# The second pair of hidden slices computed by seven block products instead of eight, with the work that feeds them moved beside the first pair

**Profiler page.** One profiled execution on the slowest core, in us unless ns is written; L12 is line 12 of the kernel. 1 busy time (PEld: TensorE's weight loads), 2 busy tenths in 40 slices (PEclk: granted clock), 3 DMA queues, 4 the chain that ended last, 5 costly groups with the idle time before them and its releaser, 6 DMA issues.

```text
span 467.1 us, 8303 instructions
## 1 busy us (share of the span) xinstructions
PE 458.4 (98%) x3032; PEld 419.0 (90%) x3033; DVE 294.8 (63%) x532; ACT 228.6 (49%) x420; POOL 124.6 (27%) x139
## 2 busy tenths in 40 slices
PE   8999999999999999999999999999999999999994
PEld 4878879999999999999999899988998899889983
DVE  7469787757756665347956785698555754575231
ACT  7555464434444334337753555367545563555221
POOL 4553620060006930200323302340264112200004
PEclk9999999999999999999999999999999999999998
DMA  7999799261095324332050122022224220000003
GB/s 248 311 338 294 250 300 340 92 195 31 1 321 177 133 91 161 109 97 83 8 173 23 69 91 91 27 65 91 90 71 156 90 91 0 1 1 2 0 2 135
DMA packets 39864, 56.60 MB, mean 121 GB/s; under 512 B 2577, under 2 KB 26002, under 8 KB 39826
## 3 DMA queue, kind: packets, MB, share of 16 engines
q1 hardware_dynamic: 31362, 46.27, 29.5%
q0 software_dynamic: 1920, 6.29, 3.9%
q10 hardware_dynamic: 6544, 3.54, 2.5%
HBM read 49.41 MB, written 6.29 MB: 119 GB/s over the span
## 4 chain that ended last, share of the span: by engine, by line
PE 95%; DMA 2%; POOL 1%; DVE 1%; issue 0%; ACT 0%; POOLq 0%; DVEq 0%
PE ps L1540 9%; PE ps L1539 9%; PE ps L1541 9%; PE ps L1504 7%; PE ps L1503 7%; PE ps L1502 7%; PE ps L1396 6%; PE ps L1398 6%; PE ps L1397 6%; PE ps L1425 5%; PE ps L1427 5%; PE ps L1426 5%; PE ps L1262 2%; PE ps L1293 2%; PE ps L1289 1%; DMA rows<-x_scratch,ids 1%
## 5 line engine op out<-in xcount | busy, mean ns | idle before, releaser
L1540 PE MATMUL ps<-w_lo,h_hi 128*128 128x512 f32 x192 | 74.9, 390 | 0.0
L1539 PE MATMUL ps<-w_hi,h_hi 128*128 128x512 f32 x192 | 74.8, 390 | 0.0
L1541 PE MATMUL ps<-w_hi,h_lo 128*128 128x512 f32 x192 | 74.7, 389 | 0.0
L1157 DVE TENSOR_TENSOR stage<-ps,stage 128x384 f32<-128x384 f32 x42 | 23.4, 557 | 74.1 <-PE ps L1504 73.6
L1036 DVE TENSOR_TENSOR w_lo<-w_raw,w_hi 128x1024 fp32r<-128x1024 f32 x35 | 48.4, 1421 | 29.7 <-ACT w_hi L628 29.7
L725 ACT ACTIVATE stage<-ps 128x384 f32<-128x384 f32 x42 | 20.6, 492 | 87.9 <-PE ps L1504 87.9
L518 POOL TENSOR_TENSOR sums<-w_raw 128x256 f32<-128x256 f32 x14 | 13.2, 944 | 180.7 <-DVE x_lo L1120 153.2
L1396 PE MATMUL ps<-x_hi,w_hi 128*128 (+2 forms) x160 | 55.6, 348 | 0.0
L1398 PE MATMUL ps<-x_hi,w_lo 128*128 (+2 forms) x160 | 54.7, 342 | 0.0
L1397 PE MATMUL ps<-x_lo,w_hi 128*128 (+2 forms) x160 | 54.5, 341 | 0.0
L628 ACT ACTIVATE w_hi<-w_raw 128x1024 fp32r<-128x1024 f32 x35 | 35.3, 1052 | 23.9 <-PE ps L1427 20.5
(11 more groups left out here) (196 smaller groups left out, 999.8 us busy)
## 6 DMA issues: line engine op xcount, KB each, us to landing
w_raw<-in_moe_w SPq DMA_DIRECT2D x32, 512.0 KB, 6.5
w_raw<-in_moe_w_in SPq DMA_DIRECT2D x16, 512.0 KB, 3.3
w_raw<-in_moe_w_out SPq DMA_DIRECT2D x16, 512.0 KB, 4.9
qk_in<-in_qk SPq DMA_DIRECT2D x16, 384.0 KB, 5.2
kv_in<-in_kv SPq DMA_DIRECT2D x15, 384.0 KB, 4.8
x_scratch<-stage ACTq DMA_DIRECT2D x16, 192.0 KB, 4.9
kv_in<-in_kv ACTq DMA_DIRECT2D x1, 384.0 KB, 3.0
mask<-powers SPq DMA_DIRECT2D x6, 64.0 KB, 4.6
```

Source lines behind the costliest of these rows:

```text
L1539: pe.matmul(o, gh, wh, start=(i == 0 and f == 0), stop=False)
L1540: pe.matmul(o, gh, wl, start=False, stop=False)
L1541: ins = pe.matmul(o, gl, wh, start=False, stop=(i == NPG - 1 and f == 1))
```

**Old kernel.**

- median of 3 runs: 468.55 us (468.25 to 468.83)
- the profiled execution, its own time: 468.88 us
- its span in the profile: 467.1 us
- TensorE (PE) busy: 458.4 us, 98%
- VectorE (DVE) busy: 294.8 us, 63%
- ScalarE (ACT) busy: 228.6 us, 49%
- GpSimd (POOL) busy: 124.6 us, 27%
- mean granted TensorE clock: 0.997

**Reference program.**

```python
def _moe2_ref(x, w_in, w_out):          # x: 1536 x 512, w_in: 512 x 2048, w_out: 2048 x 512
    h = x @ w_in
    relu6 = np.clip(h + 3.0, 0.0, 6.0)
    g = h * relu6 / 6.0
    return (g @ w_out).astype(np.float32)

def reference(**kwargs):
    ...
    attn_out = _attn_ref(**attn_kwargs)
    x = np.ascontiguousarray(attn_out.transpose(0, 2, 1, 3)).reshape(B * S, H * D)
    x = _moe_ref(x=x, **moe_kwargs)
    return _moe2_ref(x=x, **moe2_kwargs)
```

**Change tried.** Pair 1 moves from the four plain blocks to the seven products, with everything that follows from it:

- GpSimd makes weight sums for pair 1 too, after the low part of its weights has been split in the stage before. The sum that overwrites a quarter of the raw weights comes after that split, so that this quarter is split once more by itself into a free place (`third_hi`, `third_lo`).
- The splits of pair 1's sums and of the first group's four differences are placed between the hinges, gates and splits of pair 0's four blocks, the last difference beside pair 1.
- The splits of pair 2's and pair 3's weights and sums follow each other behind pair 1's gates.
- The waits and counts are renumbered by one pair. TensorE's wait ahead of the first of seven products, `pe.wait_ge(s_gt, 4 * q)`, stays as it is and now holds for pair 1 too.

Left out below: the two semaphores' creation and the renumbered counts in `snapshot`, `hinge`, `add_snapshot` and `gate_product`.

```diff
--- before.py
+++ after.py
...
@@ -276,7 +277,7 @@
             return (t // NTB + 1) * SLOT + t * P
 
         def block_place(q, b):
-            f, t = (b // 2, b % 2) if q < 2 else ((0, 0), (1, 1), (0, 1), (1, 0))[b]
+            f, t = (b // 2, b % 2) if q < 1 else ((0, 0), (1, 1), (0, 1), (1, 0))[b]
             return 2 * (q % 2) + f, slice(t * HALF, (t + 1) * HALF)
 
         def sum_place(x, q):
...
@@ -290,10 +291,13 @@
 
         def first_done(eng, q):
 
-            if q < 2:
+            if q < 1:
                 eng.wait_ge(s_u, 4 * q + 4)
             else:
-                eng.wait_ge(s_p, 7 * (q - 1))
+                eng.wait_ge(s_p, 7 * q)
+
+        def third_sum(x):
+            return x[:, 2, SLOT:SLOT + 2 * P].rearrange("p (c f) -> p c f", c=2)
 
         def one(pair, size=1):
             return bass.ds(pair, size)
...
@@ -511,10 +515,12 @@
                 w = w_raw[q % 4][:, 0, :].rearrange("p (c f) -> p c f", c=KC)
                 a11, a12, a21, a22 = w[:, 0:2, 0:P], w[:, 2:4, 0:P], w[:, 0:2, P:2 * P], w[:, 2:4, P:2 * P]
                 s1, s2, s4 = (sums[:, :, k * P:(k + 1) * P] for k in range(3))
-                before = 4 * (q - 2)
+                before = 4 * (q - 1)
                 pool.wait_ge(s_w[q % 4][0], 16 * (n_slot + q // 4 + 1))
-                if q >= 3:
-                    pool.wait_ge(s_elo, q - 2)
+                if q >= 2:
+                    pool.wait_ge(s_elo, q - 1)
+                else:
+                    pool.wait_ge(s_wlo, 8 * n_slot + 3 + 6)
                 pool.tensor_tensor(s1, a21, a22, ALU.add).then_inc(s_sum, 1)
                 pool.wait_ge(s_sum, before + 1)
                 pool.tensor_tensor(s2, s1, a11, ALU.subtract).then_inc(s_sum, 1)
...
@@ -557,7 +563,7 @@
             n_first = pool.value_load(tab[0:1, 3 * NALL + 1:3 * NALL + 2], min_val=KMAX, max_val=NSLOT)
             pool.wait_ge(s_ol1, n_first + 1)
             token_differences()
-            for q in range(2, NPG + 4):
+            for q in range(1, NPG + 4):
                 weight_sums(q)
             scatter(0)
             for q in range(NPG + 4, NQ):
...
@@ -703,24 +709,30 @@
                 act.wait_ge(s_w[q % 4][part], 16 * (n_slot + q // 4 + 1))
                 if part == 0:
                     first_done(act, q - 2)
-                    act.wait_ge(s_sum, 4 * (q - 1))
+                    act.wait_ge(s_sum, 4 * q)
                 elif q >= 2:
                     act.wait_ge(s_q, q - 1)
                 act.activation(w_hi[q % 2][:, part, :], w_raw[q % 4][:, part, :], ACTF.Copy).then_inc(s_vhi, 1)
 
+            def third_hi():
+                act.wait_ge(s_sum, 3)
+                act.activation(third_sum(h_hi), w_raw[1][:, 0, :].rearrange("p (c f) -> p c f", c=KC)[:, 0:2, P:2 * P],
+                               ACTF.Copy).then_inc(s_3hi, 1)
+
             def sums_hi(q):
-                first_done(act, q - 2)
-                act.wait_ge(s_sum, 4 * (q - 1))
+                if q >= 2:
+                    first_done(act, q - 2)
+                act.wait_ge(s_sum, 4 * q)
                 act.activation(sum_place(x_hi, q), sums[:, :, :], ACTF.Copy).then_inc(s_ehi, 1)
 
             def differences_hi(g, k):
                 act.wait_ge(s_tr, 10 * g + (3, 8, 8, 10)[k])
                 if g and k >= 2:
-                    act.wait_ge(s_p, 7 * (NPG - 3) + 4)
+                    act.wait_ge(s_p, 7 * (NPG - 2) + 4)
                 act.activation(difference_place(x_hi, g, k), differences[:, k, :, :], ACTF.Copy).then_inc(s_thi, 1)
 
             def snapshot(q, product, bank, b):
-                act.wait_ge(s_p, 7 * (q - 2) + product)
+                act.wait_ge(s_p, 7 * (q - 1) + product)
                 act.wait_ge(s_glo, 4 * (q - 1) + b + 1)
                 act.activation(gated[:, b, :], ps[:, HB + bank, 0:HALF], ACTF.Copy).then_inc(s_snap, 1)
 
...
@@ -756,32 +768,39 @@
                     act.activation(y[:, t, :], ps[:, ACG + t, :], ACTF.Copy).then_inc(s_ya, 1)
 
             for q in range(NQ):
-                if q < 2:
-                    hinge(q, 0)
-                    if q:
-                        gated_hi(0, 3)
-                        split_hi(2, 0)
-                    hinge(q, 1)
-                    gated_hi(q, 0)
-                    if q:
-                        sums_hi(2)
-                    else:
-                        differences_hi(0, 0)
-                    hinge(q, 2)
-                    gated_hi(q, 1)
-                    if q:
-                        differences_hi(0, 3)
-                    else:
-                        differences_hi(0, 1)
-                    hinge(q, 3)
-                    gated_hi(q, 2)
-                    if q:
-                        gated_hi(1, 3)
-                        split_hi(1, 1)
-                        split_hi(3, 0)
-                        sums_hi(3)
-                    else:
-                        differences_hi(0, 2)
+                if q == 0:
+                    hinge(0, 0)
+                    differences_hi(0, 1)
+                    act.wait_ge(s_ol1, n_slot + 1)
+                    sums_hi(1)
+                    hinge(0, 1)
+                    gated_hi(0, 0)
+                    differences_hi(0, 0)
+                    hinge(0, 2)
+                    gated_hi(0, 1)
+                    third_hi()
+                    differences_hi(0, 2)
+                    hinge(0, 3)
+                    gated_hi(0, 2)
+                elif q == 1:
+                    snapshot(1, 1, 0, 0)
+                    differences_hi(0, 3)
+                    gated_hi(0, 3)
+                    snapshot(1, 3, 0, 2)
+                    snapshot(1, 4, 1, 1)
+                    hinge(1, 0)
+                    hinge(1, 1)
+                    gated_hi(1, 0)
+                    hinge(1, 2)
+                    hinge(1, 3)
+                    gated_hi(1, 1)
+                    split_hi(2, 0)
+                    gated_hi(1, 2)
+                    sums_hi(2)
+                    gated_hi(1, 3)
+                    split_hi(1, 1)
+                    split_hi(3, 0)
+                    sums_hi(3)
                 else:
                     snapshot(q, 1, 0, 0)
                     split_hi(q, 1)
...
@@ -1115,12 +1134,17 @@
                 dve.tensor_tensor(w_lo[q % 2][:, part, :], w_raw[q % 4][:, part, :],
                                   w_hi[q % 2][:, part, :].bitcast(F32), ALU.subtract).then_inc(s_vlo, 1)
 
+            def third_lo():
+                dve.wait_ge(s_3hi, 1)
+                dve.tensor_tensor(third_sum(h_lo), w_raw[1][:, 0, :].rearrange("p (c f) -> p c f", c=KC)[:, 0:2, P:2 * P],
+                                  third_sum(h_hi).bitcast(F32), ALU.subtract).then_inc(s_3lo, 1)
+
             def sums_lo(q):
-                dve.wait_ge(s_ehi, q - 1)
+                dve.wait_ge(s_ehi, q)
                 dve.tensor_tensor(sum_place(x_lo, q), sums[:, :, :], sum_place(x_hi, q).bitcast(F32), ALU.subtract)                   .then_inc(s_elo, 1)
 
             def differences_lo(g, k):
-                dve.wait_ge(s_thi, 4 * g + k + 1)
+                dve.wait_ge(s_thi, 4 * g + (k if g else (1, 0, 2, 3)[k]) + 1)
                 dve.tensor_tensor(difference_place(x_lo, g, k), differences[:, k, :, :],
                                   difference_place(x_hi, g, k).bitcast(F32), ALU.subtract).then_inc(s_tlo, 1)
 
...
@@ -1181,32 +1205,38 @@
                     dve.tensor_copy(y[:, t, :], ps[:, ACG + t, :]).then_inc(s_yd, 1)
 
             for q in range(NQ):
-                if q < 2:
-                    gate_product(q, 0)
-                    if q:
-                        gated_lo(0, 3)
-                        split_lo(2, 0)
-                    gate_product(q, 1)
-                    gated_lo(q, 0)
-                    if q:
-                        sums_lo(2)
-                    else:
-                        differences_lo(0, 0)
-                    gate_product(q, 2)
-                    gated_lo(q, 1)
-                    if q:
-                        differences_lo(0, 3)
-                    else:
-                        differences_lo(0, 1)
-                    gate_product(q, 3)
-                    gated_lo(q, 2)
-                    if q:
-                        gated_lo(1, 3)
-                        split_lo(1, 1)
-                        split_lo(3, 0)
-                        sums_lo(3)
-                    else:
-                        differences_lo(0, 2)
+                if q == 0:
+                    gate_product(0, 0)
+                    differences_lo(0, 1)
+                    sums_lo(1)
+                    gate_product(0, 1)
+                    gated_lo(0, 0)
+                    differences_lo(0, 0)
+                    gate_product(0, 2)
+                    gated_lo(0, 1)
+                    third_lo()
+                    gate_product(0, 3)
+                    differences_lo(0, 2)
+                    gated_lo(0, 2)
+                elif q == 1:
```

(57 more changed lines are left out.)

**Forecast.** TensorE was taken to bound the stage: 468.55 - 1.05 (removed matmuls) + 1.45 (gate wait) + 1.0 (late sums) = 469.95 us. It predicted 469.9 us, range 468.8 to 471.0, with slower at 0.63.

**Outcome.** With the change the kernel takes 473.47 us (median of 6 executions, 472.35 to 475.44) against 468.80 us beside it (6, 468.25 to 470.19).

The account below looks back on a forecast made before the run.

Parts of the forecast that it names:

- the removed work: On TensorE, the bounding engine: six of pair 1's 48 matmuls go, 6 x 0.174 = 1.05 us less.
- the wait for the last gate: Between blocks 0 and blocks 1, TensorE stands still for pair 0's last hinge and gate: 1.45 us added.
- the late sums: Pair 3's weight sums wait for a shared buffer, delaying pair 2's first copy 0.6 us and addition 0.4 us: 1.0 us added.

**Why the prediction was wrong.**

**The main cause.** The change takes six matmuls of 0.175 us off TensorE, 1.05 us, and puts TensorE into two waits that the kernel before does not have: 2.42 us ahead of pair 1's seven products, where the forecast had 1.45, and 1.63 us within pair 2's, where it had 1.0. The last stage, from its first matmul to the first of the last token products, becomes 3.0 us longer (237.03 against 234.00 us). Those are 3.0 of the measured 4.7 us. Most of the rest goes with TensorE's clock: three of the six executions had a mean clock of 0.995 and took 473.89 to 475.44 us, the other three, at 0.996 to 0.998, took 472.35 to 473.05 us. The median of all six lies 1.1 us above the median of the latter. The last 0.5 us has no cause shown; it is small beside the spread of the kernel before (468.25 to 470.19 us). With the first gap cut from 2.3 to 0.4 us and pair 2's wait gone, by reordering alone and with the seven products kept, the kernel took 469.48 us beside 469.08, with a stage of 233.86 us: as fast as before, within the interval.

**Right: the removed work.** Six matmuls at 0.174 us each were forecast to give 1.05 us. The pace is unchanged in the trace after. Pair 1's products take 7.46 us instead of 7.34 only because they restart behind a gap (the first matmul shows 0.41 us instead of 0.34).

**Right in kind, too small: the wait for the last gate.** The prediction saw that TensorE runs pair 1's products directly behind pair 0's blocks, with no token products between them, and must wait for pair 0's last hinge and gate. It took their times from the kernel before, where that gate ended 1.42 us after blocks 1 began, and put the wait at 1.45 us. The gap is 2.30 us and the restart 0.12, together 2.42. The step that failed is taking the gate's time from a row of the kernel before, although the diff puts a new instruction ahead of that gate on VectorE. The last hinge ended at 220.76 us and the gate began at 221.54, behind the low split of a quarter of the weights. With that split moved behind the gate, the recorded wait of TensorE fell from 2.14 to 1.41 us, the gap from 2.30 to 1.57 us and the stage by 0.78 us. What is left of the gap is close to the forecast.

That split was slow beside its neighbour: it took 0.95 us while GpSimd ran a weight sum, and 0.42 us when moved behind the gate, where that sum was ending. The Trainium skill, "SBUF — State Buffer", section "🔬 SBUF: two separate sides", says that VectorE with two SBUF inputs and a GpSimd instruction that reads SBUF take turns on one pair of ports. The two durations agree with it.

**Right in kind, too small: the late sums.** The prediction put the copy of pair 2's first product 0.6 us late and the first addition 0.4 us, 1.0 us in all. Pair 2's seven products took 8.97 instead of 7.34 us, 1.63 us more. The start was put right: pair 2's low sums ended 12.4 us after pair 1's seven products began, where 12.3 was forecast. But GpSimd's four sums took 3.98 us (234.73 to 238.71), not 3.6, four times 0.9, since one of them stretched to 1.6 us beside a split on VectorE. The last sum ended 16.5 us after pair 1's products began, not 15.9; the copy ended at 241.00 us, 1.0 us after TensorE needed it instead of 0.6. The chain was the forecast one: ScalarE idle 4.33 us for the sums, then two splits, then the copy. Moving those splits behind the first snapshots brought the products back to 7.34 us and the stage down by 1.50 us, although the sums came as late as ever. So late sums cost this time only through the queue on ScalarE and VectorE; what was left without it was 0.2 us in pair 3.

**Missed: the clock.** The sum had no term for what idle time does to TensorE. In all executions of the changed kernel together, 11 of 18 had a mean clock of 0.992 to 0.995 and a median of 474.03 us; the others had 472.35 us. No trace of the changed kernel itself caught the lower clock. The trace with the gap lengthened to 3.2 us shows it: the clock went to 0.50 when TensorE had been idle for 2.1 us and stayed there for about 6.8 us, with matmuls 0.32 us apart instead of 0.175, at a cost of 2.6 us. With 12 unused matmuls in the gap, the wait for the gate ended as late and the stage took 236.98 us, but all four executions kept 0.996 or more, and the median was 472.18 us against 473.58 with the gap idle on the same chip. With the gap cut to 1.6 us or less, none of 19 executions had a lower mean clock. The Trainium skill, "TensorE: Matmul & The Clock Gate", section "What's actually happening", says that "the default state is throttled, and activity releases the throttle". The trace with the longer gap agrees: the clock fell while TensorE was idle and rose again while it worked.

**The range.** 471.0 us as the upper end took the sizes of both waits as known to 1 us. In the traces they were 0.97 and 0.63 us larger than put, which alone gives 471.6 us, already outside. The clock comes on top.

**What explains nothing.** The time ahead of the last stage differed by 1.12 us between the first two traces. In a second trace of each program the order was reversed (210.52 us with the change, 211.84 without).

**What to carry to other kernels.**

When a cheaper form of a step is moved to where it follows its predecessor directly, look for the wait that other work used to hide, and compute its end with the diff's new instructions in the queues of the helping engines, not from rows of before. An instruction that waits for a late producer, put ahead of a copy that TensorE needs, hands its wait on to TensorE, even if its own result is needed much later; moving two such splits behind the copies brought pair 2's products from 8.97 back to 7.34 us here. And a gap on TensorE can cost more than its length: a gap of 2.3 us went with a lower clock in 14 of 25 executions. Breaking such a gap up gives back both the gap and the clock. Filling it with unused matmuls can give back only the clock's part, 1.4 us of the median here.

**What was not expected of the hardware.**

- With a gap of 2.3 us on TensorE the mean clock was lower in 14 of 25 executions, with one of 3.2 us in 3 of 4, with gaps of 1.6 us and less in none of 19. The lower level lasted about 6.8 us and cost 2.6 us in the one trace that shows it.
- The same VectorE subtraction of 256 columns took 0.95 us beside a GpSimd sum and 0.42 us without; GpSimd's sums of this size took about 0.73 us at their shortest and up to 1.60 us beside VectorE.
- Restarting the row of matmuls behind a wait costs 0.1 us beyond the wait: the next start comes 0.26 us after the first instead of 0.175. (The clock was 1.00 there.)
